# Attention over two batches at once in an attention and two-mixture kernel

## The diff under test

A tile now holds 64 tokens of each batch of a pair, taken with a stride of nine, so there are no tails, and each of the nine tiles uses both batches' keys and values. The queries are turned by eight matmuls against the identity, each writing 64 rows, instead of four transposes; the pooled keys are not doubled. VectorE pools the keys and values of the first two batches, GpSimd all others. Stores of the attention output go three tiles at a time. The gate weights are loaded from ScalarE's queue, the second layer's after attention. The logits no longer come in two halves. In the expert stages the table has one count for the first layer's chunks and one for all chunks, and each layer waits for its own.

```diff
+J = S // HP
+G = B // 2
+CUT = 3
...
+        xa = put("xa", [P, XB, CUT, DM])
+        qb = put("qb", [P, 2, H, J * D])
+        sums = put("sums", [SP, H, 4 * D])
+        kp = put("kp", [SP, 2, DM])
+        kd = put("kd", [P, 4, KC, SP])
+        vp = put("vp", [SP, 4, H, OW])
...
             def keys_in(b):
...
+                if 2 <= b < 4:
+                    sp.wait_ge(k0_sum1, b - 1)
+                elif b >= 4:
+                    sp.wait_ge(ksum1, b - 3)
                 sp.dma_start(kraw[:, b % 2], k[b].rearrange("h (s r) d -> s h (r d)", r=POOL)).then_inc(k_loaded[b % 2], 16)
 
             def values_in(b):
...
+                if 2 <= b < 4:
+                    sp.wait_ge(v0_sum1, b - 1)
+                elif b >= 4:
+                    sp.wait_ge(vsum1, b - 3)
                 sp.dma_start(vraw[:, b % 2], v[b].rearrange("h (s r) d -> s h (r d)", r=POOL)).then_inc(v_loaded[b % 2], 16)
 
...
+            def queries_in(g, lo, hi, done):
+                if g >= 2:
+                    sp.wait_ge(qt_done, J * (g - 1) + PRIMED)
+                for a, (top, end) in enumerate(sides):
+                    sp.dma_start(qb[top:end, g % 2, :, lo * D:hi * D],
+                                 q[2 * g + a].rearrange("h (p j) d -> p h (j d)", j=J)[:, :, lo * D:hi * D]
+                                 ).then_inc(done, 16)
 
             keys_in(0)
...
+            keys_in(1)
+            queries_in(0, 0, CUT, q0_loaded[0])
             values_in(0)
...
             values_in(1)
...
+            for n in range(1, J // CUT):
+                queries_in(0, n * CUT, (n + 1) * CUT, q0_loaded[n])
+            for g in range(1, G):
+                keys_in(2 * g)
+                keys_in(2 * g + 1)
+                queries_in(g, 0, J, q_loaded[g % 2])
+                values_in(2 * g)
+                values_in(2 * g + 1)
+                if g == 1:
+                    sp.dma_start(nz[:].rearrange("p (g j) e -> p g (j e)", j=J),
+                                 noise.rearrange("(g p j) e -> p g (j e)", g=G, j=J)).then_inc(noise_loaded, 16)
...
-            for b in range(1, B):
+            def halve(out_, a, n, done):
+                pool.tensor_tensor(out_, a[:, :, 0:n], a[:, :, n:2 * n], ALU.add).then_inc(done, 1)
+
+            def pool_keys(b):
+                n = b - 1
                 pool.wait_ge(k_loaded[b % 2], 16 * (b // 2 + 1))
...
-                pool.tensor_tensor(ksum[:], kraw[:, b % 2, :, 0:4 * D], kraw[:, b % 2, :, 4 * D:8 * D], ALU.add).then_inc(ksum1, 1)
+                halve(sums[:], kraw[:, b % 2], 4 * D, ksum1)
+                pool.wait_ge(ksum1, n)
+                halve(sums[:, :, 0:2 * D], sums, 2 * D, ksum2)
+                pool.wait_ge(ksum2, n)
+                pool.wait_ge(kt_done, b - 1 + PRIMED)
+                halve(kp[:, b % 2].rearrange("p (h d) -> p h d", d=D), sums, D, kp_ready)
+                pool.wait_ge(kp_ready, n)
+
+            def pool_values(b):
+                n = b - 1
                 pool.wait_ge(v_loaded[b % 2], 16 * (b // 2 + 1))
...
-                pool.tensor_tensor(vsum[:], vraw[:, b % 2, :, 0:4 * D], vraw[:, b % 2, :, 4 * D:8 * D], ALU.add).then_inc(vsum1, 1)
...
+                halve(sums[:], vraw[:, b % 2], 4 * D, vsum1)
+                pool.wait_ge(vsum1, n)
+                halve(sums[:, :, 0:2 * D], sums, 2 * D, vsum2)
+                pool.wait_ge(vsum2, n)
+                if b >= 4:
+                    pool.wait_ge(pv_done, J * (b // 2 - 1) + PRIMED)
+                halve(vp[:, b % 4, :, 0:D], sums, D, vp_ready)
+                pool.wait_ge(vp_ready, n)
+
+            pool.wait_ge(v0_ready, 2)
+            for g in range(1, G):
+                pool_keys(2 * g)
+                pool_keys(2 * g + 1)
+                pool_values(2 * g)
+                pool_values(2 * g + 1)
...
+            def gates_in(m, done):
+                for g, o in (((w_gate, 0), (w_noise, E)), ((w_gate2, 0), (w_out2, E)))[m]:
+                    act.dma_start(gates[:, m, :, o:o + E], g.rearrange("(c p) e -> p c e", p=P)).then_inc(done, 16)
+
+            gates_in(0, gates_loaded)
...
+            gates_in(1, gates2_loaded)
...
-                for c in range(2):
-                    halves(kp[:, :, c * D:(c + 1) * D], ksum, D, kp_done)
...
+            def tree(b, raw_, to, sum1, sum2, ready):
+                halves(sums[:], raw_[:, b % 2], 4 * D, sum1)
+                dve.wait_ge(sum1, b + 1)
+                halves(sums[:, :, 0:2 * D], sums, 2 * D, sum2)
+                dve.wait_ge(sum2, b + 1)
+                halves(to, sums, D, ready)
+                dve.wait_ge(ready, b + 1)
+
+            for b in range(2):
+                dve.wait_ge(k_loaded[b], 16)
+                tree(b, kraw, kp[:, b].rearrange("p (h d) -> p h d", d=D), k0_sum1, k0_sum2, k0_ready)
...
+                if i in (-3, -2):
+                    b = i + 3
+                    dve.wait_ge(v_loaded[b], 16)
+                    tree(b, vraw, vp[:, b, :, 0:D], v0_sum1, v0_sum2, v0_ready)
...
-                ts(tcol[:, 2:3], expert, float(CH), float(CH * (m * E + 1) + RING), ALU.mult, ALU.add)
+                ts(tcol[:, 9:10], expert, float(UNITS), float(UNITS * (m * E + 1)), ALU.mult, ALU.add)
+                ts(tcol[:, 0:2], since, tcol[:, 9:10], float(2 * E * UNITS), ALU.add, ALU.min)
+                for k, ready in ((2, 2 * KC), (4, CH)):
+                    ts(tcol[:, k:k + 1], expert, float(CH), float(CH * m * E + ready + RING), ALU.mult, ALU.add)
...
+            def keys(b):
+                pe.wait_ge(kT_ready, b + PRIMED)
+                pe.wait_ge(vw_ready, b // 2 * 2 + PRIMED)
+                if b < 2:
+                    pe.wait_ge(k0_ready, b + 1)
+                else:
+                    pe.wait_ge(kp_ready, b - 1)
+                for c in range(KC):
+                    t = pe.transpose(psX[:, 0, c * SP:(c + 1) * SP], kp[:, b % 2, c * P:(c + 1) * P], ident[0:SP, 0:SP])
                 t.then_inc(kt_done, 1)
 
             def values(b):
...
+                pe.wait_ge(kT_ready, b // 2 * 2 + 2 + PRIMED)
+                pe.wait_ge(vw_ready, b + PRIMED)
+                if b < 2:
+                    pe.wait_ge(v0_ready, b + 1)
                 else:
...
+                    pe.wait_ge(vp_ready, b - 1)
+                for hd in range(H):
+                    low, high = sides[hd % 2]
+                    t = pe.matmul(psX[low:high, 0, hd // 2 * SP:(hd // 2 + 1) * SP], vp[:, b % 4, hd, 0:D],
+                                  ident[0:SP, 0:SP], start=True, stop=True)
                 t.then_inc(vt_done, 1)
 
             def gated(b):
                 pe.wait_ge(vT_ready, b + 1 + PRIMED)
+                pe.wait_ge(vw_ready, b + PRIMED)
                 if b == 0:
                     pe.wait_ge(gbd_ready, 2)
                 for c in range(KC):
...
 
             keep_warm(WARM_UP, psO[:, 0, :])
             pe.wait_ge(consts_pool, CONSTS)
...
+            keys(0)
+            keys(1)
             for i in range(-4, NA):
+                g, step = divmod(i, J)
+                later = 0 <= g < G - 1
+                if later and step == 8:
+                    gated(2 * g + 3)
                 if tile(i + 1):
                     pe.wait_ge(prob_ready, i + 2 + PRIMED)
                     pe.wait_ge(pT_ready, i + 1 + PRIMED)
                     keep_warm(2, psT[:, 0, :])
...
+                    for hd in range(H):
+                        n = hd % 2 * 4 + hd // 2
+                        t = pe.transpose(psT[0:SP, hd // 4, hd % 4 * P:(hd % 4 + 1) * P],
                                          prob[:, (i + 1) % 2, n * SP:(n + 1) * SP], ident[:])
                     t.then_inc(pt_done, 1)
                 if tile(i + 3):
                     pe.wait_ge(qT_ready, i + 4 + PRIMED)
                     pe.wait_ge(diff_ready, i + 3 + PRIMED)
...
+                    pair = (i + 3) // J
+                    if (i + 3) % J == 0:
+                        pe.wait_ge(kT_ready, 2 * pair + 2 + PRIMED)
+                    for c in range(KC):
+                        for a, (low, high) in enumerate(sides):
+                            for e, (top, end) in enumerate(sides):
+                                t = pe.matmul(psS[top:end, a, c * SP:(c + 1) * SP], qT[low:high, (i + 3) % 2, c, top:end],
+                                              kd[low:high, (2 * pair + e) % 4, c, :], start=True, stop=True)
                     t.then_inc(s_done, 1)
                 if tile(i + 4):
...
+                    pair, j = divmod(i + 4, J)
                     pe.wait_ge(qT_ready, i + 4 + PRIMED)
...
-                        src = qtail[:, 2 * c:2 * c + 2, :].rearrange("p h d -> p (h d)") if j == RQ else \
-                            qb[:, j // (RQ + 1), 4 * half + c, m * P:(m + 1) * P]
-                        t = pe.transpose(psQ[:, 0, c * P:(c + 1) * P], src, ident[:])
+                    if pair == 0 and j % CUT == 0:
+                        pe.wait_ge(q0_loaded[j // CUT], 32)
```

(190 more changed lines are left out.)

109 lines of the change are left out of this document (13 added, 96 removed).

## The computation

```python
def _attn_ref(q, k, v):                       # q, k, v: (8, 8, 576, 64) float32
    k_p = k.reshape(B, H, Sp, 8, D).mean(axis=3)      # pooled by 8: 72 keys
    v_p = v.reshape(B, H, Sp, 8, D).mean(axis=3)
    scores = scale * np.matmul(q, k_p.transpose(0, 1, 3, 2))
    scores = scores - np.max(scores, axis=-1, keepdims=True)
    attn = np.exp(scores)
    attn = attn / (np.sum(attn, axis=-1, keepdims=True) + 1e-09)
    return np.matmul(attn, v_p)

def reference(...):
    x = attention, reordered to 4608 tokens of 512
    x = _moe_ref(x)      # noisy top-2 routing, 8 experts: relu(x @ w1[e]) @ w2[e], 512 -> 1024 -> 512
    return _moe2_ref(x)  # top-1 routing, 8 experts of the same size, each with an output gate
```

## Baseline

| | |
|---|---|
| median of three runs | 1939.08 us (1938.14 to 1945.34) |
| profiled execution | 1957.88 us, span 1955.8 us |
| TensorE busy | 1843.8 us (94%) |
| VectorE / ScalarE / GpSimd busy | 582.3 / 501.8 / 895.8 us |
| granted TensorE clock, mean | 0.969 |
| HBM traffic | 137.05 MB read, 51.12 MB written |

### One profiled run, no edit

How to read it: one execution, slowest core, us unless ns; L and a number is a source line. 1 busy time by engine, 2 the same in 40 slices (tenths; PEclk the granted TensorE clock), 3 DMA queues, 4 the chain that set the end, 5 groups by cost and what they waited for, 6 DMA issues and landing times.

```text
span 1955.8 us, 40338 instructions
## 1 busy us (share of the span) xinstructions
PE 1843.8 (94%) x11549; PEld 1498.7 (77%) x11605; DVE 582.3 (30%) x1212; ACT 501.8 (26%) x924; POOL 895.8 (46%) x847
## 2 busy tenths in 40 slices
PE   7798978999999999999999999988899996999997
PEld 4666756888888888888888888866688885888886
DVE  4666683222222222222222222202422221222221
ACT  2444442222222222222222222222322221222221
POOL 3644736355362633726427273160277638616310
PEclk8888989999999999999999999999899998999999
DMA  8776633334242432523325242163034314313100
GB/s 171 188 194 182 213 143 88 73 75 96 52 118 39 92 80 43 123 39 89 83 39 128 41 107 58 22 180 112 18 121 124 104 60 128 111 38 98 41 32 6
DMA packets 100664, 183.49 MB, mean 94 GB/s; under 512 B 19260, under 2 KB 27452, under 8 KB 100608
## 3 DMA queue, kind: packets, MB, share of 16 engines
q1 hardware_dynamic: 67808, 105.09, 18.9%
q0 software_dynamic: 24672, 58.75, 14.5%
q10 hardware_dynamic: 8128, 18.88, 2.9%
HBM read 137.05 MB, written 51.12 MB: 96 GB/s over the span
## 4 chain that ended last, share of the span: by engine, by line
PE 87%; DVE 5%; DMA 3%; issue 2%; POOL 1%; SPq 1%; ACT 0%; POOLq 0%; DVEq 0%; ACTq 0%
PE psQ L1198 11%; PE psQ L1200 11%; PE psS L1200 11%; PE psS L1199 11%; PE psS L1198 11%; PE psQ L1199 11%; PE psT L1225 5%; PE psX L1189 3%; PE psO L1140 2%; PE psT L1091 1%; PE psO L1265 1%; DMA vraw<-in_v_dram 1%; PE psT L1050 1%; DMA kraw<-in_k_dram 1%; PE psS L1104 1%
## 5 line engine op out<-in xcount | busy, mean ns | idle before, releaser
L1198 PE MATMUL psS<-W,xh 128*128 x976 | 392.7, 402 | 22.5 <-POOL W L473 17.9
L1198 PE MATMUL psQ<-W,hh 128*128 x976 | 392.5, 402 | 3.6 <-DVE hl L950 3.6
L1200 PE MATMUL psS<-W,xl 128*128 x976 | 384.5, 394 | 0.0
L1199 PE MATMUL psS<-W,xh 128*128 x976 | 383.9, 393 | 0.0
L1200 PE MATMUL psQ<-W,hl 128*128 x976 | 382.2, 392 | 0.0
L1199 PE MATMUL psQ<-W,hh 128*128 x976 | 380.3, 390 | 0.0
L531 POOL DMA_INDIRECT x<-y,scol x79 | 126.1, 1596 | 513.6 <-issue 260.8
L950 DVE TENSOR_TENSOR hl<-psT,hh 128x512 fp32r<-128x512 f32 x244 | 157.2, 686 | 635.8 <-ACT hh L701 635.8
L473 POOL TENSOR_TENSOR W<-raw,W 128x512 f32 x256 | 326.6, 1286 | 0.0
L687 ACT ACTIVATE y<-psQ,w_all 128x512 f32<-128x512 f32 x122 | 83.9, 688 | 615.0 <-PE psQ L1200 615.0
L1198 PEld LDWEIGHTS psS<-W,xh 128*128 128x128 f32 x976 | 185.0, 190 | 59.8 <-issue 24.0
(11 more groups left out here) (182 smaller groups left out, 1859.7 us busy)
## 6 DMA issues: line engine op xcount, KB each, us to landing
raw<-in_moe_w_dram SPq DMA_DIRECT2D x256, 256.0 KB, 2.7
kraw<-in_k_dram SPq DMA_DIRECT2D x8, 1152.0 KB
vraw<-in_v_dram SPq DMA_DIRECT2D x8, 1152.0 KB
x<-zeros SPq DMA_DIRECT2D x36, 256.0 KB, 2.8
x2t<-x ACTq DMA_DIRECT2D x36, 256.0 KB, 3.8
qb<-in_q_dram SPq DMA_DIRECT2D x8, 1024.0 KB, 10.8
x<-xa ACTq DMA_DIRECT2D x16, 512.0 KB, 4.8
xg<-x,gcol POOLq DMA_INDIRECT x122, 4.1
```

The source lines that it names most:

```text
L1198: pe.matmul(o, a, hi, start=(c == 0), stop=False)
L1199: pe.matmul(o, a, lo, start=False, stop=False)
L1200: last = pe.matmul(o, b_, hi, start=False, stop=(c == count - 1))
```

## A guess before measuring

TensorE was taken to bound the places that the change touches. The terms -12 - 20 + 13 + 5 + 3 summed to -11, so 1928 us, range 1908 to 1948.

## Measured

Change in run time: +1.4%.

| | before | after |
|---|---|---|
| median | 1942.21 us (1938.14 to 1951.93, 4 runs) | 1970.2 us (1968.24 to 1974.03, 4 runs) |
| ratio | | 1.0139, interval 1.0095 to 1.0183 |
| span of the profiled execution | 1955.8 us | 1972.3 us |
| first and last output product of attention | 38.6, 244.8 us | 50.4, 268.1 us |
| second expert stage, first product to last product's start | 1393.2 to 1945.5 us | 1421.1 to 1962.1 us |

The change makes the kernel 28 us slower by the medians. Ratios compare executions in the fast state alone, so a ratio and a difference of medians can disagree by several microseconds.

The account below looks back on a forecast made before the run.

Parts of the forecast that it names:

- the term for tile 9: In attention, tile 9 needs both batches of values pooled, their transfers bound by DMA: some 5 us later.
- The way to slower that I named: In attention, the pair's values land late and tile 9 waits 20 us more, giving 1948 us; slower had chance 0.17.
- Pooling ahead: In attention, GpSimd pooling ahead of time removes most of the batch boundaries' cost: about 20 us less after tile 9.
- The turn of the queries: In attention, eight half-width matmuls take 1.1 us against 0.60 for four transposes: 13 us more over 27 tiles.
- The layers' waits: In the second expert stage, waiting apart for each layer's split weights wins back 12 us of TensorE's 16.5 us wait.
- The gate loads: Behind attention, the second gate loads issue on ScalarE ahead of the exponential that routing waits for: plus 3 us.

## Review

### Why the prediction was wrong

I had forecast 1928 us (1908 to 1948) as a sum of five terms: 12 us less by the expert layers' separate waits, 20 less by pooling keys and values ahead of time, 13 more for the dearer turn of the queries, 5 more because tile 9 (the first tile of the second pair of batches) comes later, and 3 more for the gate loads. Measured were 1970.2 us.

**The main cause: queries loaded into one half of the partitions.** The changed kernel loads a pair's queries in two transfers, one into partitions 0 to 63 and one into 64 to 127, where each of the kernel before's large query loads filled all 128. With the same bytes in pieces of the same sizes sent into 128 partitions instead, the changed kernel took 1938.29 us instead of 1970.2, and its attention ended at 232.3 us instead of 268.1. That is 32 us (30 when each is set against the kernel before that was timed with it): the whole loss of 28. In the changed kernel a byte of queries held a DMA engine 1.6 times as long as before (11.0 bytes per ns against 17.6), the pieces of keys and values between them became slower too (2048 bytes in 178.4 ns against 146.7), and everything behind the queries in SyncE's queue, the values above all, came later. The kernel before, with its query loads cut into a lower and an upper half and nothing else changed, fell to 11.5 bytes per ns and took 1955.23 us against 1940.21; cut into even and odd partitions, it kept 17.0 bytes per ns and took 1939.84 us. So neither the count of 64 partitions nor that of transfers is what costs, but that the 64 lie side by side in one half. The Trainium skill's page "SBUF — State Buffer", section "Door 1: The DMA port swizzle", says that the bandwidth of a transfer depends on how many of the 16 memory ports its partitions reach, and that partitions 0 to 63 reach only eight of them, 64 to 127 the other eight. These runs agree with it in direction: 11.5 bytes per ns for halves, 17.0 for even and odd partitions, 17.6 for all.

**The step that failed** was the term for tile 9: it "now needs both batches of values pooled" and would come "some 5 us later". I priced more bytes at the old rate and did not ask what the new shape of the transfers does to the rate. Tile 9 came at 121.15 us: 25 us later than the 96.12 us that I had read, and 34 us later than the 87.25 us in an execution with the old attention that lies near its kernel's median. With the same bytes at the better rate it came at 98.01 us, so the rate alone cost 23 us there. What is left is 2 to 11 us, by which execution it is set against; the 5 us for the greater amount lie in that range and are neither confirmed nor refuted. At the low rate the amount counted as well: leaving out 7.1 MB of later queries while the first pair's stayed in halves gave 1949.59 us, better than 1970.2 and worse than all the bytes at the better rate. The way to slower that I named, values that land late, is the one that happened, at more than the 20 us that I gave it; that slower transfers would be its reason I did not foresee.

Without that cost the forecast would have held roughly: 1938.29 us lies in the range, 10 us above the forecast and 2 us below the kernel before.

**Pooling ahead was about the right size, but not tested alone.** I expected 20 us after tile 9 from GpSimd pooling ahead of time. From tile 9 to tile 35 the old attention took 147.6 us in the profile that I had read, and 143.6 and 139.4 us in two other executions (in the second the query loads were cut into even and odd partitions); the new one, with fast transfers and the queries turned by four transposes as before, took 124.9 us. That is 14.5 to 22.7 us less. The tiles without tails and the fewer stores are in this difference too, and no run takes them apart. My reason for the 20 was partly luck: the seven waits for pooled keys (17.7 us) that I read were three (12.2 us) in the execution with 143.6 us.

**The turn of the queries was right.** I had worked out 1.1 us for eight half-width matmuls against 0.60 for four transposes; the chain shows 1.02. Undoing it, on top of fast transfers, took the spacing of tiles from 4.92 to 4.38 us and the time from 1938.29 to 1926.71 us. I had put 13 us on the 27 tiles from tile 9 on; 11.6 us were measured on all 36.

**The layers' waits were right.** I expected 12 us. The second expert stage became 11 us shorter (552.3 to 541.0 us), and the kernel before with that part alone took 1931.25 us against 1940.21, ratio 0.9925.

**The gate loads were nearly right.** I put 3 us on issuing them on ScalarE ahead of the exponential, from SyncE issues of 2.3 to 3.8 us; the second layer's own two had been 3.83 and 1.49 us, and on ScalarE they took 1.02 and 1.36 us. From the last output product to the first expert product it is 65.3 us (268.1 to 333.4) against 63.5 (244.8 to 308.3): 1.8 us more, which no run puts down to the loads alone.

The account by these runs is 32 for the transfers, 12 for the turn and 2 for the gate loads, less 12 for the rest of attention (its end at 219.4 us with fast transfers and four transposes, against 231.9 with the old attention) and 9 for the layers' waits: 25 us, against 28 measured. The 12 are pooling's gain after tile 9 less tile 9's remaining delay.

### What to carry to other kernels

Before a tile is split into two halves by partition, look at the transfers that fill it: two loads, into partitions 0 to 63 and 64 to 127, one behind the other, moved a byte 1.5 to 1.8 times as slowly here as loads into all 128 in pieces of the same size (89.3 against 58.1 ns for 1024 bytes, 72.0 against 47.6 for 768, 210.2 against 119.6 for 2304), and a stream that was hidden became the limit. Where a load has to be split, even and odd partitions kept the rate (60.3 ns for 1024 bytes). Price a moved or reshaped transfer by its rate as well as its bytes: rows that show DMA busier at the same GB/s, or as busy at fewer, say that the rate has changed. And when the profiled execution is a per cent over the median, as here, read its waits in a second execution before pricing them: one wait of 16.5 us stood in all three profiles with the old expert stages, while seven waits of 17.7 us became three of 12.2.

### What the runs showed that was not expected

The kernel before varies by 30 us between executions (1927.68 to 1957.69 us in 31), the changed one by 6 in four. Attention is one place where it does: between its profiled execution and that of the kernel with only the layers' waits set apart, attention differed by 13 us with the same code. Why was not tested.

TensorE now stops within attention where the profile names nothing that it waits for. The waits of TensorE on "issue" in the kernel after, 16 to 270 us:

```profile
PE psO L1098 <- issue: 8.9, 5, 3.1
...
PE psQ L1070 <- issue: 4.9, 3, 2.4
...
PE psS L1058 <- issue: 2.4, 1, 2.4
```

In the profiled execution of the kernel before, the same engine's waits on "issue" in attention sum to 0.8 us, none over 0.2. The new ones of over 0.5 us are eight, 15.7 us together; one, 3.06 us at 109.94 us, splits a group of 32 output products in two. They go with transfers of 16384 bytes on the instruction queue. Each of the eight began at most 2.0 us after such a transfer had begun, the five of over 2 us while it was under way (those of 69.55, 109.82, 144.26, 153.35 and 166.27 us), and each ended 2.5 to 3.7 us after the transfer's start; the other 21 of the 29 such transfers in this stretch were followed by no such stop. The page "Runtime: NRT & Kernel Launch" of the Trainium skill, section "Instruction fetch mechanics", says that an engine's sequencer fetches its instructions in 16 KiB blocks over a DMA queue of its own, with the cost mostly hidden. That would fit these stops; no run here separates the fetch from other causes. With queries in 128 partitions the stops of over 0.5 us were four, 5.8 us together, so some 10 of the 36 us by which attention became shorter there are such stops. They aren't the changed kernel's alone: the old attention had 6.5 us of them with queries in halves and 2.8 us with even and odd partitions.
